# 24 extra TensorE matmuls ahead of the first operand, in a gated scan followed by two feed-forward layers

### Which function is being tuned?

```python
sig = 1.0 / (1.0 + np.exp(-f_logit))
f = lower_bound + (1.0 - lower_bound) * sig
for t in range(S):
    h = f[:, t] * h + (1.0 - f[:, t]) * x[:, t];  y[:, t] = h

h = y @ w_in1                                   # 256 -> 2048
P = a[0] + a[1]*h + a[2]*h**2 + a[3]*h**3
Q = 1.0 + abs(b[0])*abs(h) + abs(b[1])*h**2
z = (P / (Q + 1e-6)) @ w_out1                   # 2048 -> 256

out = np.maximum(z @ w_in2, 0.0)**2 @ w_out2    # 256 -> 2048 -> 256
```

### What was edited?

Before its main loop TensorE now waits for the first rounded piece of the first layer's weights (columns 0 to 511 of `win[0][0]`), and then does 24 matmuls of 128x128 by 128x512 that use this piece as both operands. They write half of `y2`, which nobody reads before it is written again. All else is as before.

```diff
+AHEAD = 24
...
+            pe.wait_ge(w_hi, 1)
+            for _ in range(AHEAD):
+                nc.tensor.matmul(y2[:, 0, :], win[0][0][:, 0, 0:P], win[0][0][:, 0, 0:TOK], start=True, stop=True)
 
             for n in range(GROUPS + LAG_DOWN2):
                 order = ((up1, 0), (down2, LAG_DOWN2), (down1, LAG_DOWN1), (up2, LAG_UP2))
```

### Where does the old version spend its time?

One profiled execution on the slowest core, in us unless ns is written; L12 is line 12 of the kernel. 1 busy time (PEld: TensorE's weight loads), 2 busy tenths in 40 slices (PEclk: granted clock), 3 DMA queues, 4 the chain that ended last, 5 costly groups with the idle time before them and its releaser, 6 DMA issues.

```text
span 1127.2 us, 12082 instructions
## 1 busy us (share of the span) xinstructions
PE 1061.3 (94%) x4608; PEld 875.0 (78%) x4608; DVE 978.2 (87%) x821; ACT 886.3 (79%) x894; POOL 241.8 (21%) x105
## 2 busy tenths in 40 slices
PE   3667899999999999999999999999999999999998
PEld 2555788788888888888888888888888888888776
DVE  5998999899999999899899989989989989878622
ACT  4766888878878888888888788888878887787654
POOL 1322432212122221212122121212222121221000
PEclk9887999999999999999999999999999999999999
DMA  9100001000001000001001000000000000000000
GB/s 322 46 11 27 1 9 30 17 10 28 19 10 28 19 10 29 1 19 38 1 19 37 1 19 20 19 19 19 19 19 19 19 19 1 1 19 1 1 19 19
DMA packets 16600, 27.83 MB, mean 25 GB/s; under 512 B 1184, under 2 KB 6048, under 8 KB 16544
## 3 DMA queue, kind: packets, MB, share of 16 engines
q1 hardware_dynamic: 15856, 25.80, 7.2%
q10 hardware_dynamic: 688, 1.28, 0.3%
HBM read 20.84 MB, written 6.23 MB: 24 GB/s over the span
## 4 chain that ended last, share of the span: by engine, by line
PE 69%; DVE 19%; issue 6%; ACT 5%; DMA 0%; DVEq 0%; ACTq 0%
PE h L198 35%; PE y L198 34%; DVE p_sb L426 3%; DVE lin_sb L423 3%; DVE p_sb L438 3%; DVE g_hi L434 3%; DVE q_sb L436 2%; DVE gate_sb L392 2%; DVE g_lo L440 2%; ACT q_sb L331 1%; ACT relu_sb L323 1%; ACT relu_sb L319 1%; DVE x_lo L416 1%; ACT lin_sb L329 0%; DVE hid_sb L398 0%
## 5 line engine op out<-in xcount | busy, mean ns | idle before, releaser
L511 POOL TENSOR_TENSOR g_lo<-relu_sb,g_hi 128x1024 fp32r<-128x1024 f32 (+1 forms) x85 | 203.4, 2393 | 716.2 <-ACT q_sb L331 696.8
L198 PE MATMUL y<-g_hi,wout_hi 128*128 128x512 f32 (+1 forms) x768 | 302.7, 394 | 33.1 <-DVE g_lo L440 25.6
L198 PE MATMUL h<-x_hi,win_hi 128*128 128x512 f32 (+1 forms) x768 | 302.6, 394 | 29.7 <-DVE x_lo L462 16.3
L198 PE MATMUL h<-x_lo,win_hi 128*128 128x512 f32 (+1 forms) x768 | 301.1, 392 | 0.0
L198 PE MATMUL h<-x_hi,win_lo 128*128 128x512 f32 (+1 forms) x768 | 300.9, 392 | 0.0
L198 PE MATMUL y<-g_lo,wout_hi 128*128 128x512 f32 (+1 forms) x768 | 300.1, 391 | 0.0
L198 PE MATMUL y<-g_hi,wout_lo 128*128 128x512 f32 (+1 forms) x768 | 299.9, 391 | 0.0
L319 ACT ACTIVATE relu_sb<-h 128x1024 f32<-128x1024 f32 (+1 forms) x96 | 97.9, 1019 | 162.3 <-PE h L198 150.2
L198 PEld LDWEIGHTS y<-g_hi,wout_hi 128*128 128x128 f32 x768 | 145.7, 190 | 71.3 <-issue 25.2
L198 PEld LDWEIGHTS h<-x_hi,win_hi 128*128 128x128 f32 x768 | 146.9, 191 | 61.9 <-issue 16.3
L423 DVE TENSOR_TENSOR lin_sb<-lin_sb,h 128x1024 f32<-128x1024 f32 (+1 forms) x96 | 115.8, 1206 | 78.7 <-ACT q_sb L331 78.7
(11 more groups left out here) (36 smaller groups left out, 933.6 us busy)
## 6 DMA issues: line engine op xcount, KB each, us to landing
gate_sb<-f_logit_dram SPq DMA_DIRECT2D x22, 256.0 KB, 2.7
hid_sb<-x_dram SPq DMA_DIRECT2D x11, 512.0 KB, 3.7
out_dram<-y_sb SPq DMA_DIRECT2D x10, 512.0 KB, 2.8
wout_raw<-moe_w_out_dram SPq DMA_DIRECT2D x8, 512.0 KB, 10.5
win_raw<-moe_w_in_dram SPq DMA_DIRECT2D x6, 512.0 KB, 9.6
win_raw<-moe_w_in_dram ACTq DMA_DIRECT2D x2, 512.0 KB, 6.9
out_dram<-y_sb SPq DMA_DIRECT2D x2, 256.0 KB, 2.0
hid_sb<-x_dram SPq DMA_DIRECT2D x1, 448.0 KB, 7.1
```

What stands on the lines that cost most here:

```text
L198: last = nc.tensor.matmul(dst, w[wi], m[mi], start=start and i == 0, stop=stop and i == 2)
L511: nc.gpsimd.tensor_tensor(lo, act2, hi.bitcast(F32), ALU.subtract).then_inc(g2lo_done, 1)
```

### What were the times without the change?

| | |
|---|---|
| time, median of 3 runs | 1129.07 us (1128.89 to 1130.97) |
| the profiled execution's own time | 1129.25 us |
| its span | 1127.2 us |
| mean granted TensorE clock | 0.983 of full speed |
| TensorE matmuls busy | 1061.3 us (94%), 4608 matmuls |
| VectorE busy | 978.2 us (87%) |
| ScalarE busy | 886.3 us (79%) |
| GpSimd busy | 241.8 us (21%) |

### Did it help?

Run time stayed within half a per cent, down by 0.21%.

| | before | after |
|---|---|---|
| time, median of 20 runs each | 1130.84 us (1128.89 to 1132.53) | 1128.12 us (1126.33 to 1130.58) |
| span of the profiled execution | 1127.2 us | 1124.5 us |
| mean granted clock in it | 0.983 | 0.986 |
| matmuls, TensorE busy | 4608, 1061.3 us | 4632, 1064.1 us |

The ratio is 0.9979, with a 95% interval of 0.9973 to 0.9986: the change makes the kernel faster by 0.21%, or 2.4 us (0.0021 x 1130.84); the two medians themselves lie 2.7 us apart. The forecast was 2.2 us less. The median of before had been 1129.07 us when it was taken from 3 runs; from 20 it is 1.8 us higher, so the time after is 1.2 us above the 1126.9 us forecast although the gain is not smaller.

What follows compares the result with a forecast made beforehand. The prediction took TensorE to bound the later stage (816 of 827 us busy), with gain possible only through its clock at the start. 1129.07 less 2.2 us for the first burst gave 1126.9 us, between 1125.0 and 1129.3.

Steps and rivals of the forecast that it cites:

- Main cause: First twelve real matmuls, on the chain: at the fast clock 2.6 us instead of 4.83, so 2.2 us less.
- The added work fits in the gap: Before the first operand at 16.33 us: 14 or 7 added matmuls run slow, ending at 16.3 or 14.9 us, costing nothing.
- The strongest way to a slower kernel: Clock stays low on added work until 18.2 us; first real matmul 1.9 us late: 1131.0 us; slower by more 0.05.
- The shift is carried to the end: From the first burst, the 2.2 us gain should carry on to the stage TensorE itself bounds.
- the chain closed: After the first burst, ScalarE and VectorE take h onward in a chain with nothing tied to a fixed moment.
- restarts at the low clock: Later stretches of the start, where TensorE drops to the low clock between bursts, may give or take 1 to 2 us.
- the starting point of the sum: Whole-kernel time before the change, taken as 1129.07 us, from which 2.2 us was subtracted.

### Why was the prediction right, and which of its terms were off?

**Main cause, as forecast.** TensorE had been idle for 16 us, and its first twelve matmuls, which stand on the chain, ran at the 1.2 GHz level in 4.83 us. With 24 matmuls of 512 columns ahead of them the clock is at 2.4 GHz when the first operand comes, and they take 2.68 us: 2.15 us less, forecast as 2.2. That this is the clock and nothing else that a first use may prepare is shown by the run with 24 matmuls of 32 columns: as many instructions, weight loads slow throughout (285 to 333 ns), first burst 4.72 us, time unchanged (ratio 1.0001, 0.9992 to 1.0011). The changed kernel gained in both series of runs: by 0.21% (0.14 to 0.27) with 20 runs of each kernel, and by 0.17% (0.08 to 0.26) in a second series of 24 runs of the kernel before and 11 of the changed one. The Trainium skill, in "TensorE: Matmul & The Clock Gate", section "What's actually happening", says that the throttled clock is the default and activity releases it. The traces agree: distances of 0.37 us at 16.3 us in the kernel before, of 0.20 us there in the changed one.

**The added work fits in the gap.** The forecast was that 7 to 14 of the 24 run slow and that they end at 14.9 to 16.3 us (its own paces add up to 14.8 and 16.2). By their starts about 11 did in the first trace of the changed kernel, and they ended at 15.7 us, in front of an operand that came at 16.2: a margin of 0.5 us. In the second trace about 12 did; they ended at 15.90, and the first real matmul started at 16.00, so hardly 0.1 us was left. 24 is thus close to the most that fits. With 48 of them the kernel took 1132.86 us, 4.55 us more than with 24 measured beside it.

**The strongest way to a slower kernel** was that the clock stays low on the added work, so that it lasts to 18.2 us. It did not occur in either trace of the changed kernel; the clock had risen near 12.5 us. How early it rises differs between executions: the first real matmuls ran 6.1 us at the low clock in the kernel before (16.33 to 22.4 us) and 4.3 us in the run with 32 columns (16.09 to 20.4). Whether the added work ends a little late in some executions that have no trace is not known.

**The shift is carried to the end: right on average, not step by step.** The forecast called the chain closed and gave 1 to 2 us for restarts at the low clock. The run with 48 confirms the first to about 1 us: 4.84 us later at the first real matmul, 4.55 us later at the end. The second can be followed by the start times of the same VectorE instructions in the kernel before and in two executions of the changed kernel, all in us (lin_sb belongs to the rational function, x_lo is the unrounded rest of an operand):

| VectorE instruction | before | after, first trace | after, second trace |
|---|---|---|---|
| first lin_sb multiply | 23.29 | 21.03 (-2.26) | 20.81 (-2.48) |
| x_lo of the second tile | 86.24 | 84.61 (-1.63) | 84.69 (-1.55) |
| x_lo from y near 200 us | 200.55 | 199.39 (-1.16) | 198.01 (-2.54) |
| x_lo from y near 1067 us | 1068.54 | 1067.41 (-1.13) | 1065.98 (-2.56) |
| last copy to y_sb | 1124.13 | 1121.38 (-2.75) | 1121.60 (-2.53) |

The first row holds more than the burst: the first operand came 0.10 us earlier than before in the first trace and 0.33 us earlier in the second; the rest is 2.15 us, within 0.01, in both. From 200 to 1067 us, where TensorE is the bound at the high clock, a shift stays as it is to 0.03 us. It changes in the stretches where TensorE starts again after waits. Between 23 and 86 us some 0.6 us of the gain is lost in the first trace (0.9 in the second): the burst that began at 36.54 us before now begins at 34.28, but the clock rises at nearly the same moment of the run as in the trace of before. The kernel before, and after, on either side of that moment:

```profile
39.29 0.49 PE L198 MATMUL y<-g_lo,wout_hi 128*128 128x448 f32 x1
39.62 0.36 PE L198 MATMUL y<-g_hi,wout_lo 128*128 128x448 f32 x1
```

```profile
39.27 0.58 PE L200 MATMUL h<-x_lo,win_hi 128*128 128x448 f32 x1
39.65 0.41 PE L200 MATMUL h<-x_hi,win_lo 128*128 128x448 f32 x1
```

Begun 2.26 us earlier, the burst is slow for longer: its 12 matmuls take 4.82 us, and they and the next 12 have come onto the chain. That moment is no fixed one, though: in the run with 32 columns the burst began at 36.19 us, almost as before, and the clock rose only near 40.9. Farther on, the burst near 87 us went from 4.52 to 3.03 us, and one near 112 us from 3.03 to 5.49. In the chain of the kernel before:

```profile
87.51 4.52 PE h L198 x12
...
98.03 4.41 PE h L198 x12
...
116.08 3.03 PE y L198 x12
119.11 2.45 PE h L198 x12
```

and in that of the first trace of the changed kernel:

```profile
85.89 3.03 PE h L200 x12
...
112.17 5.49 PE y L200 x12
117.66 2.77 PE h L200 x12
```

In the second trace of the changed kernel the last two took 4.38 and 2.45 us, 1.43 us less in all, which is the difference of the two columns of the table at 200 us (1.38 us). In the run with 32 columns, whose time is that of the kernel before, the same instructions move from 0.36 us early at the first of them to 1.63 us late near 200 us. One execution thus gains or loses about 2 us on the way there, as the forecast said, and that explains the two spans: 2.26 us up to the first lin_sb multiply, less 1.13 that the restarts took by 1067 us, and 1.6 from the restart at 1083 us, together 2.7 us.

Not all of it need be luck. Both traces of the changed kernel have the burst at 34 us slow (4.82 us) and the one at 86 us fast (3.03 and 3.01); the traces of before, of 32 columns and of 48 matmuls have the latter at 4.5 to 4.6 us. The change may thus have moved some restarts for good, some to the better and some to the worse. On average little is left of it: the ratios of the two series give 2.4 and 1.9 us, and the fastest runs of the second, 1128.46 and 1126.41 us, lie 2.05 apart, all near the 2.15 us of the first burst. The intervals (1.6 to 3.1 us in the first series) leave room for some tenths of lasting gain or loss, and no run here separates them.

**The step that missed** is the starting point of the sum. 1129.07 us was the median of 3 runs; over 20 runs the same kernel had 1130.84, and over the 24 of the second series 1129.90. The forecast of 1126.9 us is therefore 1.2 us low against 1128.12, more than its error on the gain.

### What carries over to other kernels?

Where TensorE idles until its first operand and its first burst is on the path, fill the end of that gap with unused matmuls of full width; the gain is the slow burst less the fast one, once, and here was 2.15 us of 4.83. They need an operand that is there early, a PSUM tile that is free, and an end before the operand comes: what goes past it is paid (4.55 of 4.84 us were). The width matters: as many matmuls of 32 columns gained nothing. And when a kernel restarts TensorE many times, one pair of traces doesn't give the size of an effect of 2 us: follow one instruction's start time through both and see where the shift changes.

### What did the runs show of the hardware?

- How busy the page of the profile calls TensorE says little on its clock. 24 matmuls of 32 columns kept it busy for 5.3 us and left its weight loads at 333 ns; 24 of 512 columns, busy for 7.9 us, brought them to 187.
- The column of the granted clock reads 1.00 in the first 20 us of both kernels, also from 16.3 to 22 us of the kernel before, where matmuls of 448 columns started 0.37 us apart, which is 1.2 GHz. Later stretches agree with the pace (0.54 from 35 to 40 us). At the start of a kernel the distances are to be believed. The mean over the whole kernel, 0.983 before and 0.986 after, leaves out the first burst for the same reason.
- A matmul of 32 columns with its own weight load took 0.21 us at the low clock (23 distances in 4.9 us), half of the 0.427 us of one with 512. A sixteenth of the columns saves only half of the time; the weight load of 128 columns, which stayed, is the likely bound, though no run varied it.
- The same burst after the same wait of 2.03 us took 4.61 us in one execution and 3.01 us in another of the same kernel. The Trainium skill, in "TensorE: Matmul & The Clock Gate", section "What's actually happening", calls the number of slow matmuls variable from run to run; these traces agree. The 20 executions of the changed kernel fall into three groups: spans of 1124.3 to 1125.1 us at a mean clock of 0.985 or 0.986 (7 of them), 1125.8 to 1127.1 us at 0.982 or 0.983 (11), and 1128.3 to 1128.6 us at 0.977 (2). This one burst does not make the groups: both traces of the changed kernel, with spans of 1124.5 and 1124.7 us, are in the range of the first, one with the burst fast and one with it slow.
